# Clustered attention on one core: scores computed once, probabilities turned by TensorE, one fp32 product per block

## What was changed

Scores are computed once, with queries on the partitions and with their sign turned. VectorE copies them to SBUF with a clip and takes the row minimum in the same instruction; ScalarE takes the exponential in place with that minimum as bias and sums the rows on the way. TensorE turns the probabilities in 12 steps per head (three 128x128 transposes each) into two PSUM tiles; ScalarE copies out the even steps, VectorE the odd ones; one fp32 product of 384 columns per step follows two steps later. The reciprocals of the sums are turned by TensorE ("R") and multiplied in by VectorE when it takes the output from PSUM. Leading and remaining parts of the probabilities and values, the value sums, the maxima's rows, the counts of keys and the way through DRAM are gone. GpSimd copies q's leading part and the values. The cluster chain of pair p+1 is spread over steps 3 to 9 of the pair's first head; the masks of its first head come after ScalarE's work of step 10.

```diff
+        WORK = {(0, 1): ("L", 0), (0, 5): ("R", 0), (0, 7): ("X", 0), (0, 9): ("X", 1),
+                (1, 3): ("X", 2), (1, 5): ("R", 0), (1, 7): ("X", 3)}      # even steps: ("S", step // 2)
...
@@ scalar
+            def weigh(n, e, t):
+                act.wait_ge(s_done, NT * n + t + 1)
+                act.activation(probs[e][:, t, :], probs[e][:, t, :], ACT.Exp, bias=low[e][:, t:t + 1], scale=-1.0,
+                               accum_out=sums[e][:, t:t + 1]).then_inc(exp_done, 1)
+            def block_out(n, step):
...
+                copy(probs_t[step % 4][:], pt[0]).then_inc(pt_act, 1)
...
+                    for step in range(STEPS):
+                        if step % 2 == 0:
+                            block_out(n, step)
+                        kind, x = work(e, step, p) or (None, 0)
+                        if kind == "X":
+                            parts(p + 2, b, x, w[u % 2])
+                        if kind == "R":
+                            recip_out(n, e, w[u % 2])
+                        if kind == "S":
+                            weigh(n + 1, 1 - e, x)
+                        u += 1 if kind else 0
+                        if not (isinstance(p, int) and p + 1 >= NPAIR):
+                            if e == 0 and step == 10:
+                                masks(p + 1, nb, 0)
+                            if e == 1 and step == 2:
+                                masks(p + 1, nb, 1)
...
@@ vector
+            def clip(n, e, t, tile):
+                dve.wait_ge(scores_ready, NT * n + t + 1)
...
+                dve.tensor_scalar(two(probs[e][:, t, :]), tile, -FLOOR, None, ALU.min, ALU.min,
+                                  accum_out=low[e][:, t:t + 1]).then_inc(s_done, 1)
...
+            CHAIN = {3: (0,), 4: (1,), 5: (2,), 6: (3,), 7: (4,), 8: (5,), 9: (6,)}
...
+                        if kind == "S":
+                            clip(n + 1, 1 - e, x, tile)
+                        if step % 2 == 1:
+                            block_out(n, step)
+                        if kind == "X":
+                            parts(p + 2, b, x, tile)
+                        if step == 2:
+                            reciprocals(n, e)
...
+                        if step == 9:
+                            normalize(n, e, 0, b, i)
+                        if e == 0 and tile_l is not None and step in CHAIN:
+                            clusters(p + 1, tile_l, CHAIN[step])
...
@@ tensor
+            def scores(m, b, e, t, tile):
                 if t == 0:
+                    pe.wait_ge(masked, 4 * m + 2 * e + 2)
                 for c in range(2):
+                    cols = slice(HALF * c, HALF * c + HALF)
+                    mm(tile[:, c, :], q1[b][e][:, P * t:P * t + P], k1[b][e][:, cols], True, False)
+                    op = mm(tile[:, c, :], q2[b][e][0:80, P * t:P * t + P], k2[b][e][0:80, cols], False, True)
                 op.then_inc(scores_ready, 1)
...
+            def turn_probs(n, e, step):
+                c, block_no = divmod(step, NT)
...
+                if later(STEPS * n + step, 2):
+                    pe.wait_ge((pt_act, pt_dve)[step % 2], NT * n + step // 2)
+                for t in range(3):
+                    op = pe.transpose(pt[step % 2][:, P * t:P * t + P],
+                                      probs[e][:, 3 * c + t, P * block_no:P * block_no + P], identity[:])
+                op.then_inc(pt_ready, 1)
+            def weigh_values(n, p, b, step):
+                c, block_no = divmod(step, NT)
+                pe.wait_ge((pt_act, pt_dve)[step % 2], NT * n + step // 2 + 1)
...
+                mm(o_ps[:, c, :], v_two[b][:, block_no, :], probs_t[step % 4][:], block_no == 0, block_no == NT - 1) \
+                    .then_inc(pv_done, 1)
-            for a, x in ((v_hi, probs_hi), (v_hi, probs_lo), (v_lo, probs_hi)):
-                    for c in range(2):
-                        op = mm(o_ps[:, c, :], a[e][:, j, :], x[j % 3][:, HALF * c:HALF * c + HALF],
-                                j == 0 and (a, x) == (v_hi, probs_hi), False)
```

More of the change, by code:

```diff
@@ L54, in attention @@
         v_raw = [sbuf(f"v_raw{b}", [P, 2, NT, D]) for b in range(2)]
+        v_two = [sbuf(f"v_two{b}", [P, NT, P]) for b in range(2)]
         q_dup = [sbuf(f"q_dup{b}", [P, 2 * NT, 2, D]) for b in range(2)]
@@ L63, in attention @@
         k2 = [[sbuf(f"k2_{b}{e}", [P, S], F32R) for e in range(2)] for b in range(2)]
[L65 to L76, removed]
+        probs = [sbuf(f"probs{e}", [P, NT, S]) for e in range(2)]
+        probs_t = [sbuf(f"probs_t{x}", [P, HALF]) for x in range(4)]
+        low = [sbuf(f"low{e}", [P, NT]) for e in range(2)]
+        sums = [sbuf(f"sums{e}", [P, NT]) for e in range(2)]
+        sums_eps = sbuf("sums_eps", [P, NT])
+        recip = [sbuf(f"recip{e}", [P, NT]) for e in range(2)]
+        recip_rows = [sbuf(f"recip_rows{e}", [P, S]) for e in range(2)]
         cen = sbuf("cen", [P, D])
@@ L105, in attention @@
[L105 to L110, removed]
         w = [psum(f"work_ps{x}", [P, 2, 512])[:, :, 0:HALF] for x in range(2)]
+        pt = [psum(f"probs_turned_ps{x}", [P, 512])[:, 0:HALF] for x in range(2)]
         o_ps = psum("output_ps", [P, 2, 512])[:, :, 0:HALF]
[L114 to L119, removed]
@@ L132, in attention @@
-        WORK = {(0, 0): [("S", 0), ("S", 1)], (0, 1): [("S", 2), ("S", 3)],
[4 rows of a table removed]
[L138 to L148, removed]
@@ new lines, in attention @@
+        q_in = [[sem(f"q_in{b}{e}") for e in range(2)] for b in range(2)]
+        k_in = [[sem(f"k_in{b}{e}") for e in range(2)] for b in range(2)]
+        v_in = [sem(f"v_in{b}") for b in range(2)]
+        STEPS = 2 * NT
+        WORK = {(0, 1): ("L", 0), (0, 5): ("R", 0), (0, 7): ("X", 0), (0, 9): ("X", 1),
+                (1, 3): ("X", 2), (1, 5): ("R", 0), (1, 7): ("X", 3)}
+        START = [("X", x, 0) for x in range(4)] + [("L", 0, 0)] + [("X", x, 1) for x in range(4)] \
+            + [("S", t, 0) for t in range(NT)]
@@ new lines, in later, with work @@
+        def later(n, by):
+            return not isinstance(n, int) or n >= by
+        def work(e, step, p):
+            if step % 2 == 0:
+                return None if e == 1 and isinstance(p, int) and p == NPAIR - 1 else ("S", step // 2)
+            kind, x = WORK.get((e, step), (None, 0))
+            if kind == "L" and isinstance(p, int) and p + 1 >= NPAIR:
+                return None
+            if kind == "X" and isinstance(p, int) and p + 2 >= NPAIR:
+                return None
+            return (kind, x) if kind else None
@@ L179, in load_qk @@
                     sp.wait_ge(turned, 4 * p - 4)
-                for src, dst, done in ((q, q_dup, q_in), (k, k_dup, k_in)):
-                    for e in range(2):
-                        one = slice(2 * i + e, 2 * i + e + 1) if isinstance(i, int) else bass.ds(2 * i + e, 1)
+                for e in range(2):
+                    one = slice(2 * i + e, 2 * i + e + 1) if isinstance(i, int) else bass.ds(2 * i + e, 1)
+                    for src, dst, done in ((q, q_dup, q_in), (k, k_dup, k_in)):
                         tokens = src[b, one].rearrange("h (p t) d -> p (h t) d", p=P)
                         for side in range(2):
-                            sp.dma_start(dst[b][:, NT * e:NT * e + NT, side, :], tokens).then_inc(done[b], 16)
+                            sp.dma_start(dst[b][:, NT * e:NT * e + NT, side, :], tokens).then_inc(done[b][e], 16)
             def load_v(p, b, i, again):
@@ L218, in _ @@
             load_v(1, 1, 0, False)
[L219 to L222, removed]
+            for b in range(2):
+                load_qk(2 + b, b, 1, True)
+                load_v(2 + b, b, 1, True)
             with sp.Fori(1, NPAIR // 2 - 1) as i:
                 for b in range(2):
[L225 to L231, removed]
+                    load_qk(2 * i + b + 2, b, i + 1, True)
+                    load_v(2 * i + b + 2, b, i + 1, True)
         @block.gpsimd
@@ L323, in _, with pair, copy @@
+            def pair(p, b, i, u):
+                nb, ni = 1 - b, i + b
+                if not (isinstance(p, int) and p + 1 >= NPAIR):
+                    tables(p + 1, ni)
+                    copy_v(p + 1, nb, ni)
+                if not (isinstance(p, int) and p + 2 >= NPAIR):
+                    copy_q(p + 2, b, 0)
+                    copy_q(p + 2, b, 1)
+                return u
+            main_loop(pool, pair)
         @block.scalar
         def _(act):
-            def copy(out, in_):
-                return act.activation(out, in_, ACT.Copy)
+            def copy(out, in_, scale=1.0):
+                return act.activation(out, in_, ACT.Copy, scale=scale)
@@ L333, in parts @@
                 act.wait_ge(turned, 4 * p + x + 1)
[L334 to L340 removed]
+                if x % 2 == 0:
+                    copy(two(q1[b][x // 2][:]), tile, -(D ** -0.5)).then_inc(act_parts, 1)
+                else:
```

(245 more changed lines are left out.)

318 lines of the change are left out of this document (75 added, 243 removed), and 4 rows, old and new, of the table WORK.

## The computation

```python
# q, k, v: (2, 8, 768, 64); centroids: (8, 16, 64)
q_assign = np.argmax(np.einsum('bhsd,hcd->bhsc', q_n, c_n), axis=-1)   # nearest centroid, also for k
mask = q_assign[:, :, :, None] == k_assign[:, :, None, :]
scores = scale * np.matmul(q, k.transpose(0, 1, 3, 2))
scores = np.where(mask, scores, -1000000000.0)
scores = scores - np.max(scores, axis=-1, keepdims=True)
attn = np.exp(scores)
attn = attn / (np.sum(attn, axis=-1, keepdims=True) + 1e-09)
out = np.matmul(attn, v)
# then: a dense feed-forward layer on the 1536 tokens, then 8 experts, one per token
```

## Where the time went without the edit

| what | value |
|---|---|
| median of 3 runs | 975.45 us (972.46 to 982.36) |
| the profiled execution's own time (its span) | 980.3 us |
| PE busy | 875.7 us (89%) |
| DVE busy | 484.0 us (49%) |
| ACT busy | 387.7 us (40%) |
| POOL busy | 132.1 us (13%) |
| first turned scores to the last | 44.0 to 385.5 us |
| first work of the dense stage (`x_hi`) | 402.1 us |

### One profiled run, no edit

How to read it: one execution, slowest core, us unless ns; L and a number is a source line. 1 busy time by engine, 2 the same in 40 slices (tenths; PEclk the granted TensorE clock), 3 DMA queues, 4 the chain that set the end, 5 groups by cost and what they waited for, 6 DMA issues and landing times. The chain is left out here.

```text
span 980.3 us, 11925 instructions
## 1 busy us (share of the span) xinstructions
PE 875.7 (89%) x3873; PEld 672.5 (69%) x3874; DVE 484.0 (49%) x735; ACT 387.7 (40%) x524; POOL 132.1 (13%) x221
## 2 busy tenths in 40 slices
PE   4699898989989898399999999999469999999996
PEld 3588888878879797288888888887434444444443
DVE  4678788878878777666444343333510101101010
ACT  2477678676867666344342233222001111111111
POOL 6101122111311102100000000000011121211211
PEclk9799999989999899699999999999569999999998
DMA  8030303031210000232110001000696865101010
GB/s 211 16 81 1 97 1 98 19 80 37 60 32 0 17 1 17 88 128 86 44 43 1 1 1 43 0 0 29 226 335 236 318 225 186 43 21 43 26 32 16
DMA packets 82661, 72.04 MB, mean 73 GB/s; under 512 B 53695, under 2 KB 63935, under 8 KB 82626
## 3 DMA queue, kind: packets, MB, share of 16 engines
q1 hardware_dynamic: 79906, 63.72, 20.5%
q0 software_dynamic: 2720, 7.87, 2.4%
HBM read 65.19 MB, written 7.39 MB: 74 GB/s over the span
## 5 line engine op out<-in xcount | busy, mean ns | idle before, releaser
L1333 DVE COPY h_t<-ht_ps 128x512 f32<-128x512 f32 x32 | 22.0, 687 | 213.3 <-PE ht_ps L1385 213.3
L1394 PE MATMUL y_ps<-weights,h_t 128*128 x256 | 114.1, 598 | 2.1 <-issue 2.1
L1376 PE MATMUL h_ps<-weights,xg_t 128*128 x256 | 114.2, 599 | 1.0 <-DVE xg_t L1324 1.0
L560 DVE TENSOR_TENSOR probs_lo<-probs,probs_hi 128x768 fp32r<-128x768 f32 x96 | 98.9, 1038 | 18.2 <-ACT probs_hi L326 17.1
L888 ACT ACTIVATE act_f<-act_f,scale_bias 128x512 f32<-128x512 f32 x48 | 39.2, 816 | 165.4 <-DVE act_f L943 165.4
L400 ACT ACTIVATE probs<-scores_turned_ps 128x768 f32<-128x768 f32 x96 | 77.6, 808 | 64.6 <-PE scores_turned_ps L619 64.2
L522 DVE TENSOR_REDUCE row_max<-work_ps 128x1 f32<-128x768 f32 x96 | 89.1, 951 | 20.9 <-PE work_ps L619 20.4
L619 PE MATMUL work_ps<-k,q 128*128 128x384 f32 (+1 forms) x384 | 87.1, 364 | 11.8 <-ACT k L346 7.0
L1376 PEld LDWEIGHTS h_ps<-weights,xg_t 128*128 128x128 f32 x256 | 49.2, 193 | 63.1 <-issue 63.1
L971 PE MATMUL h_ps<-x_hi,w_hi 128*128 128x512 f32 x192 | 76.8, 400 | 15.9 <-DVE w_lo L902 15.9
L619 PE MATMUL scores_turned_ps<-q,k 128*128 128x384 f32 x384 | 87.0, 349 | 2.3 <-ACT q L326 1.5
(11 more groups left out here) (192 smaller groups left out, 1291.9 us busy)
## 6 DMA issues: line engine op xcount, KB each, us to landing
weights<-in_moe_w_dram SPq DMA_DIRECT2D x16, 2048.0 KB, 10.8
q_dup<-in_q_dram SPq DMA_DIRECT2D x32, 192.0 KB, 3.4
k_dup<-in_k_dram SPq DMA_DIRECT2D x32, 192.0 KB, 3.6
w_stage<-in_moe_w_in_dram SPq DMA_DIRECT2D x16, 256.0 KB, 2.6
w_stage<-in_moe_w_out_dram SPq DMA_DIRECT2D x16, 256.0 KB, 2.9
v_raw<-in_v_dram SPq DMA_DIRECT2D x8, 384.0 KB, 3.8
x_rows<-x SPq DMA_DIRECT2D x12, 256.0 KB, 2.3
recip_all<-recip_rows SPq DMA_DIRECT2D x14, 192.0 KB, 3.3
```

The source lines that it names most:

```text
L560: dve.tensor_tensor(probs_lo[j % 3][:], probs[j % 2][:], probs_hi[j % 3][:], ALU.subtract) \
L1333: dve.tensor_copy(h_t[half][:], ht_ps[half][:]).then_inc(ht_copied, 1)
L1376: op = pe.matmul(h_ps[half][:], xg_t[x][:, a, :], weights[:, bass.ds(base + F2 * a + 512 * half, 512)], start=a == 0, stop=a == KD - 1)
L1394: op = pe.matmul(y_ps[x][:], h_t[f // 4][:, f % 4, :], weights[:, bass.ds(base + W1 + DM * f, DM)], start=f == 0, stop=f == KF - 1)
```

## Expected

TensorE's queue was taken to set attention's pace. From 975 us, +35 for the loop over pairs, -9 for the tail and -3 for the start gave near 997, taken as 994 us, range 960 to 1022.

## On the chip

Run time went up by 1.6%.

| what | before | after |
|---|---|---|
| median of 4 runs | 978.9 us (972.5 to 982.9) | 993.8 us (985.4 to 996.4) |
| after over before | | 1.0158, 95% interval 1.0118 to 1.0198 |
| the profiled execution (its span) | 980.3 us | 991.2 us |
| PE / DVE / ACT / POOL busy | 875.7 / 484.0 / 387.7 / 132.1 us | 882.0 / 404.2 / 332.8 / 77.6 us |
| first work of the dense stage (`x_hi`) | 402.1 us | 413.7 us |

The change made the kernel 1.6% slower. VectorE, ScalarE and GpSimd lost 80, 55 and 54 us of work, and the end of attention still came 11.6 us later. What follows the first `x_hi` took the same time in both (578.2 and 577.5 us), so the whole difference of the two traces lies in attention.

What follows compares the result with a forecast made beforehand.

Steps and rivals of the forecast that it cites:

- a longer loop over the pairs of heads: Attention: stalls and TensorE's products bring a pair to 47 to 48 us against 42.7, +35 us.
- a shorter tail behind it: End of attention, last product to dense stage: 10 us falls to about 1, -9 in the sum.
- an earlier start: Start of attention: loads counted by head start the work 2 us or so earlier, -3 in the sum.
- The stall: Attention, clip-to-masks chain through VectorE's queue: TensorE stalls some 4 us a pair there and 3 us elsewhere.
- TensorE's own work: Attention: products and transposes removed and added raise TensorE's sum by about 1.5 us a head, 24 us in all.
- the fp32 product: Attention's new output products: 12 a head, 384 columns at 0.65 to 0.67 us, two records each, 7.8 us a head.
- The transposes: Attention, turning the probabilities on TensorE: 36 more a head at 0.13 us each, +4.6 us.
- the 18.7 us: Attention before the change: TensorE's 48 score, 40 output and 8 logits products and 18 transposes per head.
- Waits that should go: Attention before the change: waits like those for probs_lo, 16 us in all, should go as VectorE and ScalarE lose work.
- The other side: Attention: if the two-step lead hides copies and masks, 20.3 us a head, about 952 us; faster by over 1%: 0.25.

## Afterwards

### Why the prediction was right, and where its terms were off

The forecast was 994 us, the measured median 993.8. The direction, the mechanism and the place were right; that the number was met within 0.2 us is luck, since several sizes were off and cancelled. The forecast added up a longer loop over the pairs of heads (+35 us), a shorter tail behind it (-9) and an earlier start (-3), to 975. That makes 998 (it says 997), 23 us more than before, and was taken down to 994. In the two traces the loop grew by 26.0 us, the tail gave back 9.3 and the start 5.0: 11.7 us. By the medians the change cost 14.9 us, counted from 978.9 and not from 975.

**The main cause.** The change is slower because of the place of the masks in the in-order queues, not because of what it computes. The masks of the next pair (one-hots of the clusters, written into rows of q and k) come at the end of a chain that runs through VectorE and ScalarE in turn (parts of k, one-hots, clip, exponential, masks), and TensorE needs them two steps later for its scores. TensorE waited 31.4 us for them in 7 waits. With that wait alone taken away (the scores left without the mask, attention's instructions all kept), attention ended 29.2 us earlier, at 384.5 us instead of 413.7, and before the 402.1 us of the old kernel. With the masks given to GpSimd and the chain that makes the one-hots ending three steps earlier, with the same work and the same result, the kernel took 927.9 us: 5.1% less than before. With the masks given to GpSimd alone it took 969.8 us. How much the earlier chain would do with the masks left to ScalarE stays open.

**The stall.** The forecast walked the queues and found that TensorE would stall for some 4 us in each pair ahead of the scores that need the masks, and for 3 us at other places. This was the step that gave the right side, and it held: 4.5 us a pair at the masks (31.4 us in 7 waits), and 2.8 us elsewhere (11.0 us for a shared PSUM tile until the cluster logits were read from it, and 8.8 for the tile in which the reciprocals are turned, over 7 pairs). The loop took 46.5 us a pair (371.8 us from the first turning of probabilities to the last, by 8) where 47 to 48 had been forecast, and 42.7 before. That these agree so well is partly luck: the forecast added up a full pair and set it against a mean that holds the last pair, which has no next pair to prepare and is shorter. Full pairs took 48.4 to 51.8 us, and 44.4 to 46.0 before.

**TensorE's own work.** The forecast let it rise by about 1.5 us a head, 24 us in all, from 18.7 us. This rise was too large. For the new kernel the sum was nearly right: in the kernel of 927.9 us, with nearly all waits gone, a full pair took 40.0 us at full clock, 20.0 a head. In it the fp32 product had the right price, 0.645 us for 384 columns, in two records. The transposes were put too high, at 0.13 us by a merged row that holds the latency of its last record; in a row of steps that wait for nothing, three take 0.33 us, 0.11 each, which for the 36 new ones makes about 0.7 us a head less. For the old kernel the sum was too low: its full pairs less some 4 us of waits in each (32.8 us in the loop) leave 40 to 42 us, 20 to 21 a head, with a clock between 0.94 and 1.00. An estimate from these is that TensorE's own work per pair is about the same in both schemes; what the 18.7 us lack stays open. Nor do the new products alone set the pace: with the turned probabilities and the values rounded to fp32r, which takes an estimated 62 us from TensorE, attention ended only 34.2 us earlier, since TensorE then waited longer for the same results.

**The clock was not in the sum.** TensorE came out of each long wait for the masks at half its rate. In the kernel after, the products behind a wait of 4.88 us ran so for 4.6 us, 216.2 to 220.8 us, in which half the time, 2.3 us, is lost. Over 7 pairs that would be an estimated 16 us. It is what brings full pairs above the 47 to 48 us of the forecast: the 40.0 us of a full pair nearly without waits, 6.6 us more of waits (51.2 less 5.1 us, over 7 pairs) and these 2.3 us make 48.9 us, by estimate, where 48.4 to 51.8 were measured.

**The tail and the start.** The tail, from the last product of attention to the first work of the dense stage, was to fall by 9 us and fell from 10.2 to 0.9, as forecast. The start was to come some 2 us earlier (the sum took 3) and came 5 us earlier.

**Waits that should go.** The forecast expected the waits for the remaining parts of the probabilities (`probs_lo`) to vanish. They did (16.0 us, and 7.6 us for the columns of the maxima), and the stalls above took their place: 32.8 us of waits in the loop became 51.2.

**The other side.** For the case that the masks come early enough and TensorE runs nearly unstalled, the forecast gave 20.3 us a head and 952 us (its own terms, 975 - 16 - 9 - 3, make 947). With the masks by GpSimd and the earlier chain the kernel took 927.9. The time of a full pair was right, 40.0 us for 40.6, but it had again been set against the mean of 42.7 and not against the 44.4 to 46.0 of full pairs. By the mean, this loop took 37.9 us a pair (303.2 us by 8, counted as above), and that is 22 of the 24 us by which 952 was too high.

### What to carry to other kernels

When work moves between engines, a sum of busy times per engine doesn't give the new pace: here VectorE, ScalarE and GpSimd lost work, no engine was full, and the loop still grew. Walk one period through the in-order queues and ask of each result how many steps it is ready ahead of its use; a result at the end of a chain over two engines belongs as early as its inputs allow, or on the engine that is idle. If a new kernel is slower with all engines less busy, look at the longest wait of the busiest engine and at its clock before giving up the new scheme: the same scheme in another order was the fastest of all here.

### What the runs showed of the hardware

The granted clock of TensorE followed its own idle time. Stretches of the kernel after around the wait shown above (columns as before):

```profile
205.00:211.00 6.00, 6.00 (x37) 4.74 (x35) 4.30 (x8) 3.10 (x6) 0.82 (x1) 1.00 0.00 0
211.00:216.00 5.00, 0.33 (x3) 0.09 (x1) 2.74 (x6) 2.64 (x4) 0.00 (x0) 0.84 0.00 0
216.00:221.00 5.00, 4.79 (x12) 3.40 (x13) 1.52 (x3) 1.58 (x4) 0.00 (x0) 0.50 0.00 0
221.00:226.00 5.00, 5.00 (x30) 4.05 (x29) 1.77 (x5) 3.20 (x5) 0.00 (x0) 0.98 0.00 2
```

Busy at 1.00, that is 2.4 GHz; idle from 211 to 216 us, in which the clock falls; then five busy microseconds at 0.50, 1.2 GHz, and back. Four score products and the next output product took 2.7 us at the lower level and 1.4 us at the higher one. A wait of 1.8 us was followed by a slow stretch in one pair (granted clock 0.50 from 198 to 200 us) and by none in the next (at 248 us, clock 1.00). The Trainium skill, page "TensorE: Matmul & The Clock Gate", part "The HAM clock gate", says that the gate gives TensorE one of two clocks, 1.2 or 2.4 GHz, and that idle time takes it to the lower one; this trace agrees, with 0.50 behind the long wait and 1.00 ahead of it.

GpSimd wrote a mask of 16 partitions by 768 columns in 0.82 us, where ScalarE had taken 0.84 us. The engine that was free was also hardly dearer: two masks followed each other at 1.0 us there and at 0.86 us on ScalarE.
